# Queries and keys of later pairs loaded in 32-dimension blocks and turned on VectorE

## What was changed

Behind the prologue, each pair's queries arrive as four blocks, one for each head and half of its 64 dimensions: 32 partitions of 18 pieces of 32 floats (128 bytes). The keys arrive as four blocks of 24 partitions with 24 pieces of 32 floats; VectorE adds up the eight keys of each group in that layout, over 128 partitions (the eight rows left over in each block are set to zero once). One VectorE transpose in blocks of 32x32 turns the queries, a second one the pooled keys, straight into the operands of the scores. TensorE's seven transposes, ScalarE's two copies and VectorE's one copy of a pair go away, and the score scale moves into the exponential.

```diff
+    q_blocks = q.rearrange("b h (c i) (g j) -> b h g i c j", i=32, j=32)
+    k_blocks = k.rearrange("b h (i n) (g j) -> b h g i n j", i=24, j=32)
...
+        KB = SP // 24
+        q_spread = att[:, 0:S].rearrange("p (c j) -> p c j", j=32)
+        k_spread = att[:, S:S + 32 * KB].rearrange("p (c j) -> p c j", j=32)
+        k_turned = att[:, S + 32 * KB:S + 64 * KB]
+        k_rows = att[:, 768:768 + 32 * KB * POOL].rearrange("p (c n j) -> p c n j", c=KB, j=32)
...
+            def load_blocks(b, i):
+                for h in range(2):
+                    for d in range(D // 32):
+                        at = (D // 32 * h + d) * 32
+                        sp.dma_start(q_spread[at:at + 32],
+                                     q_blocks[bass.ds(b, 1), 2 * i + h, d].rearrange("b i c j -> i (b c) j")
+                                     ).then_inc(queries_in, DMA)
+
+            def load_key_blocks(b, i):
+                for h in range(2):
+                    for d in range(D // 32):
+                        at = (D // 32 * h + d) * 32
+                        sp.dma_start(k_rows[at:at + 24].rearrange("p c n j -> p (c n) j"),
+                                     k_blocks[bass.ds(b, 1), 2 * i + h, d].rearrange("b i n j -> i (b n) j")
+                                     ).then_inc(keys_in, DMA)
+
+            def load_next_blocks(n, b, i):
+
+                sp.wait_ge(keys_pooled, n + 1)
+                if isinstance(n, int) and n < EARLY:
+                    sp.wait_ge(spread_set, 1)
+                load_key_blocks(b, i)
+                if isinstance(n, int) and n < EARLY:
+                    sp.wait_ge(qk_turned, n + 1)
+                else:
+                    sp.wait_ge(q_copied, n + 1)
+                load_blocks(b, i)
...
-                if what == "qk":
+                if what == "qk" and n + 1 < EARLY:
                     load_next_keys(n, (n + 1) // PAIRS, (n + 1) % PAIRS)
+                if what == "qk" and n + 1 == EARLY:
+                    load_next_blocks(n, (n + 1) // PAIRS, (n + 1) % PAIRS)
...
             def qk(n):
 
-                early = isinstance(n, int) and n < EARLY
-                if early and n == 0:
+                if n == 0:
...
-                if not early:
-                    pe.wait_ge(x_act, n)
-                    pe.wait_ge(x_dve, n)
...
@@ -642,13 +679,18 @@
             def scores(n):
 
 
+                early = isinstance(n, int) and n < EARLY
                 pe.wait_ge(qk_copied, n + 1)
                 pe.wait_ge(q_copied, n + 1)
+                if not early:
+                    pe.wait_ge(x_act, n)
+                    pe.wait_ge(x_dve, n)
+                keys = k_t if early else k_turned[:, 0:SP]
                 for u in range(U):
                     for h in range(2):
                         dims = slice(h * D, (h + 1) * D)
                         last = pe.matmul(ps[0:ROWS, SECOND + h, u * SP:(u + 1) * SP],
-                                         q_t[dims, u * ROWS:(u + 1) * ROWS], k_t[dims, :],
+                                         q_t[dims, u * ROWS:(u + 1) * ROWS], keys[dims, :],
                                          start=True, stop=True)
...
-                    stages = {"qk": lambda: qk(n), "scores": lambda: scores(n), "pv": lambda: pv(n)}
-                    if attend and f % 4 in BEFORE:
-                        stages[BEFORE[f % 4]]()
+                    stages = {"scores": lambda: scores(n), "pv": lambda: pv(n)}
...
-            def exp(n):
+            def exp(n, scale=1.0):
                 for h in range(2):
                     act.wait_ge(shifted, 2 * n + h + 1)
-                    act.activation(powers[:, h], probs[:, h, :, 0:SP], ACT.Exp).then_inc(exp_done, 1)
+                    act.activation(powers[:, h], probs[:, h, :, 0:SP], ACT.Exp, scale=scale).then_inc(exp_done, 1)
...
+                if n == EARLY - 1:
+                    dve.wait_ge(keys_pooled, EARLY)
+                    dve.memset(k_rows[:, :, :, :], 0.0).then_inc(spread_set, 1)
+
+            def pool_blocks(n):
+                dve.wait_ge(keys_in, 4 * DMA * n - (4 * EARLY - 4 - 3 * (EARLY - 1)) * DMA)
+                if isinstance(n, int) and n == EARLY:
+                    dve.wait_ge(qk_turned, n)
+                dve.tensor_reduce(k_spread[:, :, :], k_rows[:, :, :, :].rearrange("p c n j -> p c j n"),
+                                  AX_X, ALU.add).then_inc(keys_pooled, 1)
 
...
-            def copy_q(n):
-
-                dve.wait_ge(qk_turned, n + 1)
-                dve.tensor_copy(q_t[:, HS:S], ps[:, SECOND + 1, 0:HS]).then_inc(q_copied, 1)
+            def turn_queries(n):
+                dve.wait_ge(queries_in, 4 * DMA * n - (4 * EARLY - 4) * DMA)
+                dve.wait_ge(scores_done, n)
+                dve.transpose(q_t[:, :], q_spread[:, :, :].rearrange("p c j -> p (c j)")).then_inc(q_copied, 1)
+
+            def turn_keys(n):
+                dve.wait_ge(keys_pooled, n + 1)
+                dve.wait_ge(scores_done, n)
+                dve.transpose(k_turned[:, :].rearrange("p (i c) -> p c i", c=KB), k_spread[:, :, :]).then_inc(qk_copied, 1)
...
+            turn_queries(EARLY)
...
-                        copy_q(n)
+                        turn_keys(n)
                         pool_values(n)
                     if attend and j == 1:
                         dve.wait_ge(exp_done, 2 * n + 2)
                         normalize(n, 3 * (n + EARLY), slice(0, 2))
                     if attend and j == 2 and f < STEPS - 2:
                         turn_probs(n, 1)
+                    if attend and j == 3 and (f // 4 < pairs - 1 or pairs == PAIRS):
+                        turn_queries(n + 1)
...
-                        pool_keys(n + 1)
+                        pool_blocks(n + 1)
```

More of the change, by code:

```diff
@@ L177, in build @@
         values_in = sem("values_in")
+        queries_in = sem("queries_in")
+        spread_set = sem("spread_set")
         keys_pooled = sem("keys_pooled")
@@ L313, in rows_of_kind @@
             return sum(h % 2 == half % 2 and (h, k) <= (half, i) for h, k in ROW_BLOCKS)
-        BEFORE = {0: "qk"}
         BETWEEN = {0: "scores", 3: "pv"}
@@ L476, in load_next_pair @@
             def load_next_pair(n, b, i):
-                load_next_keys(n, b, i)
+                load_next_blocks(n, b, i)
                 load_next_values(n, b, i)
@@ L630, in qk @@
                 pe.wait_ge(keys_pooled, n + 1)
-                if early and n:
+                if n:
                     pe.wait_ge(probs_ready, 2 * n)
-                if not early:
-                    pe.wait_ge(x_act, n)
-                    pe.wait_ge(x_dve, n)
                 for u in range(U):
@@ L883, in copy_qk @@
                 act.wait_ge(qk_turned, n + 1)
-                if isinstance(n, int) and n < EARLY:
-                    copy(q_t[:, HS:S], ps[:, SECOND + 1, 0:HS])
+                copy(q_t[:, HS:S], ps[:, SECOND + 1, 0:HS])
                 copy(q_t[:, 0:HS], ps[:, SECOND, 0:HS])
                 copy(k_t[:, :], ps[:, SECOND, HS:HS + SP], SCORE_SCALE).then_inc(qk_copied, 1)
-            def exp(n):
+            def exp(n, scale=1.0):
                 for h in range(2):
                     act.wait_ge(shifted, 2 * n + h + 1)
-                    act.activation(powers[:, h], probs[:, h, :, 0:SP], ACT.Exp).then_inc(exp_done, 1)
+                    act.activation(powers[:, h], probs[:, h, :, 0:SP], ACT.Exp, scale=scale).then_inc(exp_done, 1)
             def early_copy(n, h):
@@ L980, in tile @@
                     j, attend = f % 4, f // 4 < pairs
-                    if attend and j == 0:
-                        copy_qk(n)
                     if attend and j == 1:
-                        exp(n)
+                        exp(n, SCORE_SCALE)
                     if attend and j == 3:
@@ L1211, in _ @@
                 if what == "pool_keys":
-                    pool_keys(n)
+                    if n < EARLY:
+                        pool_keys(n)
+                    else:
+                        pool_blocks(n)
                 if what == "pool_values":
```

## The computation

```python
def _attn_ref(q, k, v):                       # (8, 8, 576, 64) each, f32
    k_p = k.reshape(B, H, Sp, pool, D).mean(axis=3)      # pool = 8, Sp = 72
    v_p = v.reshape(B, H, Sp, pool, D).mean(axis=3)
    scores = scale * np.matmul(q, k_p.transpose(0, 1, 3, 2))
    scores = scores - np.max(scores, axis=-1, keepdims=True)
    attn = np.exp(scores)
    attn = attn / (np.sum(attn, axis=-1, keepdims=True) + 1e-09)
    return np.matmul(attn, v_p)
...
    x = attn_out.transpose(0, 2, 1, 3).reshape(B * S, H * D)     # 4608 x 512
    h = x @ w_in; x = np.maximum(0.01 * h, h) @ w_out            # 512 -> 2048 -> 512
    x = ((x @ w1) * (x @ w2)) @ w3 @ w_out2                      # 512 -> 1024 -> 512
```

## Where the time went without the edit

| | before |
|---|---|
| median of 3 runs | 1517.47 us (1517.09 to 1518.74) |
| profiled execution, its own time | 1519.7 us |
| its span | 1518.0 us |
| TensorE busy | 1500.5 us (99%) |
| VectorE busy | 906.4 us (60%) |
| ScalarE busy | 447.6 us (29%) |
| DMA packets | 101533, 210.57 MB, 45152 of them under 512 B |

### Its profile

The page is one execution under the profiler, slowest core; times in us unless marked ns, Lnnn a source line. Parts: engine busy times, 40 slices in busy tenths (PEclk is TensorE's granted clock), DMA queues, the critical chain, the costliest instruction groups (busy, mean ns, idle before and its releaser), DMA issues.

```text
span 1518.0 us, 20865 instructions
## 1 busy us (share of the span) xinstructions
PE 1500.5 (99%) x7564; PEld 1239.3 (82%) x7564; DVE 906.4 (60%) x1356; ACT 447.6 (29%) x831; POOL 270.0 (18%) x290
## 2 busy tenths in 40 slices
PE   7999999999999999999999999999999999999999
PEld 5777778787777787877788888888889889888987
DVE  5777888887878888878752233433533524525423
ACT  4422322322323223223222222322222323223221
POOL 2688344052210110200000010001002010020000
PEclk9999999999999999999999999999999999999999
DMA  6664453344331423332111021464375466547532
GB/s 197 200 180 140 133 152 124 106 136 145 96 111 59 138 66 102 116 98 65 40 37 56 0 84 41 155 252 164 142 297 201 173 223 232 208 156 277 221 124 102
DMA packets 101533, 210.57 MB, mean 139 GB/s; under 512 B 45152, under 2 KB 49248, under 8 KB 101472
## 3 DMA queue, kind: packets, MB, share of 16 engines
q1 hardware_dynamic: 93024, 176.18, 34.2%
q0 software_dynamic: 8448, 33.56, 6.5%
HBM read 161.48 MB, written 48.23 MB: 138 GB/s over the span
## 4 chain that ended last, share of the span: by engine, by line
PE 89%; DVE 5%; issue 2%; DMA 2%; ACT 1%; SPq 0%; POOL 0%; DVEq 0%; ACTq 0%
PE ps L619 48%; PE ps L776 23%; PE ps L797 13%; PE ps L679 2%; PE ps L650 2%; DVE att L1141 1%; PE ps L637 1%; DVE ps L1172 1%; DMA att<-in_q 1%; ACT fr L879 1%; DVE att L1106 1%; DVE ps L1115 1%; DMA io<-in_moe_w 1%; DMA io<-in_moe_w_out 0%; DVE att L1108 0%
## 5 line engine op out<-in xcount | busy, mean ns | idle before, releaser
L619 PE MATMUL ps<-fr 128*128 128x512 f32 x3648 | 862.8, 394 | 2.7 <-DVE fr L1181 1.4
L619 PEld LDWEIGHTS ps<-fr 128*128 128x128 f32 x3648 | 676.5, 188 | 159.5 <-issue 14.0
L776 PE MATMUL ps<-fr 128*128 128x448 f32 (+1 forms) x1680 | 351.9, 370 | 0.0
L776 PEld LDWEIGHTS ps<-fr 128*128 128x128 f32 x1680 | 315.5, 188 | 33.8
L797 PE MATMUL ps<-fr 128*128 128x512 f32 x864 | 199.4, 389 | 0.0
L797 PEld LDWEIGHTS ps<-fr 128*128 128x128 f32 x864 | 162.2, 188 | 33.2
L1172 DVE TENSOR_TENSOR ps<-g,ps 128x512 f32<-128x512 f32 x144 | 99.8, 693 | 134.5 <-ACT g L879 133.0
L879 ACT ACTIVATE att<-ps 128x448 f32<-128x448 f32 (+4 forms) x237 | 103.4, 458 | 250.5 <-PE ps L776 131.9
L879 ACT ACTIVATE g<-ps 128x512 f32<-128x512 f32 x152 | 90.7, 597 | 276.4 <-PE ps L619 272.4
L879 ACT ACTIVATE fr<-ps 128x512 fp32r<-128x512 f32 (+1 forms) x168 | 97.3, 586 | 194.5 <-DVE ps L1172 180.8
L1167 DVE TENSOR_TENSOR fr<-ps,fr 128x512 fp32r<-128x512 f32 x144 | 99.5, 691 | 85.6 <-ACT fr L879 85.6
(11 more groups left out here) (69 smaller groups left out, 843.5 us busy)
## 6 DMA issues: line engine op xcount, KB each, us to landing
fr<-w_w_sums_scratch SPq DMA_DIRECT2D x80, 896.0 KB, 4.8
fr<-w_w_out_split_scratch SPq DMA_DIRECT2D x40, 512.0 KB, 7.4
w_w_sums_scratch<-fr POOLq DMA_DIRECT2D x16, 896.0 KB, 4.1
att<-in_k SPq DMA_DIRECT2D x32, 288.0 KB
att<-in_q SPq DMA_DIRECT2D x64, 144.0 KB, 3.6
att<-in_v SPq DMA_DIRECT2D x32, 288.0 KB
y_scratch<-io SPq DMA_DIRECT2D x36, 256.0 KB, 2.3
io<-x_scratch SPq DMA_DIRECT2D x8, 1024.0 KB, 5.2
```

The lines of the kernel that those rows point to most:

```text
L619: last = pe.matmul(dst, s_, m_, start=start and j == 0 and e == 0, stop=stop and j == len(terms) - 1 and e == 2)
L776: done = pe.matmul(dst, st, mv, start=i < 3 and j == 0 and e == 0, stop=j == 1 and e == 2, skip_group_check=True)
```

## A guess before measuring

TensorE, busy 99.77% from 400 to 500 us, was taken as the bound. Removing 0.52 us of transposes from each of 27 pairs gives 14 us, with VectorE and loads not late: 1503 us, range 1498 to 1510.

## Measured

New time over old: 0.9901, so faster.

| | before | after |
|---|---|---|
| median, runs of the two kernels side by side | 1518.03 us (4 runs, 1517.09 to 1518.74) | 1502.80 us (4 runs, 1502.48 to 1504.93) |
| ratio of the runs | | 0.9901, interval 0.9889 to 0.9913 |
| span of the profiled execution | 1518.0 us | 1503.2 us |
| DMA packets | 101533 | 192793, of the same 210.57 MB |

The change makes the kernel 1.0% faster, 15.2 us of the medians. First the busy times of the engines after, by stretch; columns are stretch, length, then busy time of each engine, granted clock, DMA share and GB/s. The line answers to the one of the earlier trace rows.

What follows compares the result with a forecast made beforehand.

Steps and rivals of the forecast that it cites:

- What bounds the pairs: From 400 to 500 us TensorE, busy 99.77%, sets the time; work removed from it comes off unless VectorE or loads become late.
- The price of the slot: Per pair behind the prologue, TensorE's seven transposes take 0.52 us (422.80 to 423.32 us); 27 pairs give 14 us.
- VectorE as a bystander: In each later pair VectorE gains about 0.1 us of work, which its idle time takes in.
- The 19% of idle time: VectorE's idle share, given beside its extra work of about 0.1 us per pair.
- a whole stage ahead of their use: VectorE's new pooling and transposes in each later pair stand one whole stage before they are needed.
- The loads: Per pair 4,608 packets of 128 bytes at 41 ns take 12 us of the 25 us between transposes, and fit.
- The rival in which a packet costs 100 ns: Blocks take 29 us per pair, VectorE and TensorE wait some 4 us per pair, about 1625 us; chance of slower 0.08.

## Looking back

### Why the prediction was right, and where its sum was off

The forecast was 1503 us with a range of 1498 to 1510; the kernel took 1502.8 us. The main cause is TensorE's slot: seven transposes a pair, 27 times, taken out of the order of work of an engine that is 99.8% busy there. With seven transposes of a constant put back in that slot, and all else as changed, the kernel took 1519.84 us against 1518.1 us for the old one. With the transposes alone left out of the old kernel it took 1502.12 us. Loads, layout and copies add nothing to the gain.

- **What bounds the pairs.** Named as TensorE; right. It is busy 99.77% of 400 to 500 us before and after, so removed work is removed time.
- **The price of the slot.** Taken as 0.52 us, from the first transpose's start to the next ordinary matmul, and so 14 us in all. This term was too small: from the first matmul of the step to the scores TensorE takes 6.35 us with the transposes and 5.71 us without, so 0.64 us a pair, and 27 pairs measured 684.37 us before and 667.05 us after, 17.3 us. That the transposes begin just when the next ordinary matmul would have had its turn was right (2.91 us behind the first matmul with them; the thirteenth matmul stands 2.90 us behind it without them). The step of the forecast that failed is where the price was taken to end, at the start of the next matmul: the twelve matmuls behind the block took 2.92 us to the scores, and the same twelve take 2.81 us without it. The second of them starts 0.31 us after the first there, and 0.22 us after it without the block.
- **What was not in the sum.** The forecast had no loss on the other side, and the traced executions have 2.5 us of it. The product with the pooled values (PV) of the fifth pair, the last of the prologue, starts 1.85 us later after the change. Of that the change is shown to cause one part: VectorE's one memset of 0.70 us stands before a pooling of values that TensorE waits for, and the pause before the fourth pair's PV was 0.48 us before, 1.27 to 1.31 us in three traced kernels with the memset, and 0.49 us with the memset moved behind that pooling. In the profiled execution the granted clock then fell to half (1.2 GHz) from about 78.6 to 82 us, which made the matmuls up to the end of the scores 1.5 us longer; that followed the pause in two of the three. The page "TensorE: Matmul & The Clock Gate" of the Trainium skill, in its part on the clock gate, gives 2.4 GHz and 1.2 GHz as the engine's two rates; the trace's granted clocks of 1.00 and 0.50 agree. The prologue also varies by itself: with the transposes alone left out of the old kernel, and its prologue untouched, the fifth PV came 2.47 us earlier than in the old kernel's trace. The last 0.67 us arise behind the last pair, in code that the change left alone and that took 745.1 to 747.4 us in the six traces; no cause is shown. So 17.3 - 1.85 - 0.67 = 14.8 us is the difference of the two spans. The forecast of 14 us lies so near to the measured 15.2 us because two errors of opposite sign nearly met; that the time came within 0.2 us of 1503 is luck.
- **VectorE as a bystander.** About 0.1 us more a pair was forecast; 0.15 us is measured (2.55 us against 2.40 us): the query transpose was cheaper than the estimate (0.77 against 0.87 us), the key transpose twice as dear (0.30 against 0.15 us). That this costs nothing is right as far as it went: pairs inside a tile became 0.64 us shorter and so did, on average, the pairs at a tile's edge. Two of its reasons were weak. The 19% of idle time are an average: with the query transpose done twice the kernel took 1508.18 us, and the trace puts an extra 0.61 us at each edge between two tiles and none inside a tile. And the new pieces were said to stand a whole stage ahead of their use; the key transpose does not. It ends 1.8 us before the scores that read it inside a tile (417.29 against 419.11 us), and 0.5 us before them at a tile's edge (394.05 against 394.56 us). After the change there is little room left at the edge.
- **The loads.** The forecast took 41 ns a packet, an average over packets of 256 bytes and of 2 KB and more; a 128-byte packet measured 12.9 ns, so the 4,608 packets of a pair cost 3.7 us of the 16 engines and not 12 us. The rival in which a packet costs 100 ns and VectorE waits for the blocks did not come: no pooling or transpose of the blocks waited for a load. The page "DMA: Bandwidth & Descriptors" of the Trainium skill says, in its specifications, that transfers under 512 bytes stay below line rate. The trace agrees: at 12.9 ns a 128-byte packet moves 9.9 GB/s on one engine, while the 16 engines together move 430 GB/s from 426 to 427 us after the change, where a store in packets of some 7 KB is on its way; that is 27 GB/s for one. It did not matter, as the bytes of a pair are few.

### What to carry to other kernels

Where one engine is full, the price of a small block in its order is what the whole stage takes with it less what the stage takes without it. Here the start of the block to the next matmul gave 0.52 us, and the stage 0.64 us. Work moved to an engine with idle time should be checked at the busiest place of the period (here the edge between two tiles, where 0.77 us more of VectorE cost 0.61 us) rather than by the average. And a one-time setting of constants belongs where nobody waits: a 0.70 us memset ahead of a pooling lengthened a pause of the full engine by 0.79 us.

### What the runs showed of the hardware that was not expected

- Small packets were cheap: 12.9 ns of a DMA engine for 128 bytes. Their issue was not: the four key loads of a pair kept SyncE 3.75 us, where one old key load took 0.35 us.
- The clock's fall is not settled by the length of the pause alone. Three traced kernels had a pause of TensorE of about 1.3 us before the PV of the prologue's fourth pair: the granted clock then fell to half in the changed kernel (1.27 us) and in the one with the query transpose done twice (1.31 us), and stayed full in the one with transposes of a constant put back (1.27 us). Before the first scores inside the tiles it fell after a pause of 1.93 us, from 98.8 to 102.2 us, in the kernel with the memset moved, and stayed full after 2.02 us in the one with the query transpose done twice. The six runs of the kernel with the memset moved spread from 1499.88 to 1509.34 us, and the slower ones have the lower mean clock in the record (1.000 in the fastest, 0.997 and 0.998 in the two slowest); that such falls make the spread is likely, but only one execution of it was traced.
- VectorE's transpose of 128x576 took 0.77 us, one instruction from SBUF to SBUF, while TensorE's result lay in PSUM and had to be copied out. "VectorE: DVE Perf Modes" of the Trainium skill, in its section on the three transpose paths, says that VectorE's turns only 32x32 blocks; the change's loads in blocks of 32 dimensions are laid out for that.
